# Making the projections, values and wo @ w1 pieces of an expert stage between its attention units, with fp32 q and k

## The chip, the cores and the metric

The kernel runs on one core of one Trainium2 chip, as one program. The metric is the device time of that core in microseconds (us). Five engines work beside each other, each through its own instructions in order: PE (TensorE) multiplies matrices, ACT (ScalarE) and DVE (VectorE) move and compute elementwise, POOL (GpSimd) computes elementwise too, and SP (SyncE) issues DMAs. They wait for one another on semaphores. PE writes to PSUM, of which there are eight banks of 512 fp32 columns: here `ps_s` has four, `ps_t` two, `ps_o` two.

## What is computed

Three stages one after the other, all in fp32: banded attention with 8 heads, a mixture of 4 expert attentions (causal, top 2 of 4 by gates), and a mixing layer with a two-layer MLP. B = 2, S = 768, model width 512, head width 64.

```python
def _moe_ref(x, w_gate, wq, wk, wv, wo):       # x: output of the first stage, [2, 768, 512]
    logits = x @ w_gate                        # gates of the top 2 of 4 experts
    for e in range(4):
        q, k, v = x @ wq[e], x @ wk[e], x @ wv[e]
        scores = scale * (q @ k.transpose(0, 2, 1))      # causal
        a = softmax(scores)
        out += gate_of(e) * (a @ v @ wo[e])
def _moe2_ref(x, U, V, w_ch1, w_ch2):
    h = x.transpose(0, 2, 1) @ U @ V
    u = x + h.transpose(0, 2, 1)
    return u + np.maximum(u @ w_ch1, 0.0) @ w_ch2
```

## The kernel before

The first stage (banded attention) ends some 117 us into the span, and its result lies transposed in `xh` and `xl`. A product that must be exact is made from split operands: `xh` is x rounded to the form fp32r, `xl` the rest, and `split_product` (line 985) issues three fp32r matmuls for each pair of operands (high by high, high by low, low by high). Products on plain fp32 tiles are single instructions in the code.

The expert stage works pair by pair: the two experts of a pair lie in the two halves of the 128 partitions, so `B * EP` = 4 pairs of (batch, expert pair). Each has six units, one for each block of 128 queries; `v` from 0 to 23 counts units, `i = v % 6` is the block, and a unit works on 128 * (i + 1) keys for each of its two heads. A unit goes through these steps:

- PE, `m_scores` (line 1130): scores into `ps_s`. q is held as high and low part side by side in 128 partitions (`mqs`), k as `mkh` and `mkl`, so two fp32r matmuls with 128 rows each make one head's scores.
- DVE, `m_attend` (line 655): adds the mask, takes the smallest negated score, writes `prob`.
- ACT, `m_exp` (line 460): the exponential and its sum. A softmax row is `prob`.
- DVE, `m_normalise` (lines 700 to 711): `seps`, `sinv`, `wgt` and the scaling of `prob`, two heads.
- PE, `m_transposes` (line 1146): transposes `prob` into the two banks of `ps_t`, up to four blocks a bank. For i of 4 or 5 a head takes two groups, so that the third and fourth group must wait until ACT has emptied a bank.
- ACT, `mevac` (line 517): copies them to `probT`.
- PE, `m_values` (line 1162): `probT` by `mv` into `ps_o`, which keeps all six blocks of a pair. ACT's `o_out` (line 525) takes it out in two pieces.

`project(pp)` makes k into `ps_t` and q into `ps_o` for a whole pair with 48 matmuls, at the fixed units 0, 6 and 12 (`PROJECT_AT`); ACT and DVE split the results (`project_hi`, `project_lo`), and SP copies the halves of k to the other partitions by DMA. `project_values` makes the values and gate logits of both batches, 12 blocks of 12 matmuls, before the first unit. The gates (`gates`, DVE lines 836 to 853) of batch 0 are made at unit 1 and those of batch 1 at unit 7.

After unit 23 comes a middle stage: transposes of the result (`natural`, line 1210), the mixing (`ranks` line 1237, `mix` line 1252), and `both_weights(0)` to `both_weights(7)`, the eight pieces of wo @ w1, each 24 matmuls of 256 columns. POOL splits w1 for them (lines 445 and 419). Then `hidden` and `whole` begin the MLP, which runs to the end of the program.

The order on every engine is written out in loops. On PE:

```python
            for v in range(M_UNIT + 1):
                if v + 2 < M_UNIT: m_scores(v + 2)
                if v and v % NT == 0: m_values(v - 1)
                if v in PROJECT_AT: project(PROJECT_AT[v])
                if v < M_UNIT: m_transposes(v)
                if v % NT: m_values(v - 1)
```

## Time and profile before

| | us |
|---|---|
| median of 3 runs (lowest, highest) | 522.91 (521.49, 524.48) |
| the profiled execution, own time | 521.91 |
| its span in the trace | 520.1 |
| first scores of the expert stage | 144.87 |
| first transpose of unit 0 | 156.23 |
| first transpose of the middle stage | 265.45 |
| first matmul of `hidden(0)` | 297.15 |

The last four are positions in the span, from its start. A matmul's record lasts longer than the time until the next may start: the records overlap, so the cost of a chain of matmuls is read from the distance of their starts. One fp32 matmul shows as two records on PE (line 1162: 168 in the code, 336 in the trace), a transpose as one.

### The profile page before, as it was taken

To read this page: it belongs to the slowest core of one execution; us is meant where nothing else is said; L and a number is where in the kernel's file an instruction comes from. 1 tells how busy PE (TensorE), PEld (TensorE's weight loads), DVE (VectorE), ACT (ScalarE), POOL (GpSimd) and SP (SyncE) were. 2 spreads that over 40 slices of the span, in tenths; PEclk is the share of its full clock that TensorE was granted. 3 is DMA by queue.
4 is the path that set the end of the run, shared out by engine and by line. 5 is a ranking of instruction groups with operands and counts; after the bars stand their busy time and mean duration, and the time that the engine had idled before them with its cause. 6 is when DMAs were issued, how large, how long until landed. Compare 5 with 4: busy or idle time off the path is not lost.

```text
span 520.1 us, 8734 instructions
## 1 busy us (share of the span) xinstructions
PE 483.1 (93%) x3368; PEld 420.2 (81%) x3368; DVE 228.5 (44%) x710; ACT 187.6 (36%) x485; POOL 80.2 (15%) x57
## 2 busy tenths in 40 slices
PE   2999999989996888978799999999999999999997
PEld 1888888869984776857589988888888788888886
DVE  3477766643479658375815512222222212222212
ACT  1676777733044557456833311111111211111112
POOL 0023300000005200050025201111122101111110
PEclk9999999988998999979999999999999999999999
DMA  6946333002015020130021101111111113211103
GB/s 224 288 120 202 113 113 113 1 1 62 1 27 164 33 61 2 32 112 1 2 82 42 39 23 41 42 42 40 42 42 41 42 38 84 81 62 42 40 1 121
DMA packets 20842, 34.54 MB, mean 66 GB/s; under 512 B 5216, under 2 KB 8160, under 8 KB 20800
## 3 DMA queue, kind: packets, MB, share of 16 engines
q1 hardware_dynamic: 20800, 33.97, 21.9%
q8 instruction: 27, 0.44, 0.3%
q14 instruction: 15, 0.12, 0.1%
HBM read 27.67 MB, written 3.15 MB: 59 GB/s over the span
## 4 chain that ended last, share of the span: by engine, by line
PE 84%; DVE 8%; ACT 3%; issue 3%; DMA 1%; SPq 0%; DVEq 0%; ACTq 0%
PE ps_s L985 25%; PE ps_o L985 16%; PE ps_t L985 13%; PE ps_o L1038 7%; PE ps_t L1019 5%; PE ps_o L1162 3%; PE ps_s L1005 3%; PE ps_t L1146 3%; DVE prob L655 3%; PE ps_s L1130 2%; PE ps_s L1004 2%; ACT prob L460 1%; PE ps_s L1002 1%; PE ps_o L1046 1%; ACT probT L517 1%
## 5 line engine op out<-in xcount | busy, mean ns | idle before, releaser
L610 ACT ACTIVATE hidh<-ps_o 128x768 fp32r<-128x768 f32 x32 | 26.0, 812 | 181.4 <-PE ps_o L985 181.4
L460 ACT ACTIVATE prob<-prob,smin 128x256 f32<-128x256 f32 (+3 forms) x144 | 77.2, 543 | 28.0 <-DVE smin L655 28.0
L968 DVE SCALAR_TENSOR_TENSOR hidl<-ps_o,hidh 128x768 fp32r<-128x768 f32 x32 | 30.6, 958 | 95.0 <-ACT hidh L610 95.0
L419 POOL TENSOR_TENSOR fl<-fraw,fh 128x512 fp32r<-128x512 f32 x32 | 41.3, 1291 | 177.6 <-DVE fh L897 177.6
L985 PE MATMUL ps_s<-hidh,fl 128*128 128x512 f32 x128 | 50.5, 394 | 0.0
L985 PE MATMUL ps_s<-hidl,fh 128*128 128x512 f32 x128 | 50.2, 392 | 0.0
L985 PE MATMUL ps_s<-hidh,fh 128*128 128x512 f32 x128 | 50.1, 391 | 0.0
L897 DVE CAST fh<-fraw 128x512 fp32r<-128x512 f32 x32 | 13.6, 426 | 71.5 <-PE ps_t L985 71.5
L985 PE MATMUL ps_o<-xl,w01h 128*128 128x256 f32 (+1 forms) x128 | 43.3, 338 | 0.0
L985 PE MATMUL ps_o<-xh,w01h 128*128 128x256 f32 (+1 forms) x128 | 43.2, 338 | 0.0
L985 PE MATMUL ps_o<-xh,w01l 128*128 128x256 f32 (+1 forms) x128 | 43.1, 337 | 0.0
L1146 PE MATMUL ps_t<-ident,prob 128*128 128x128 f32 x168 | 26.6, 293 | 16.3 <-DVE prob L711 8.2
L1146 PEld LDWEIGHTS ps_t<-ident,prob 128*128 128x128 f32 x168 | 19.6, 149 | 21.6 <-DVE prob L711 10.0
L1038 PE MATMUL ps_o<-vN,probT 128*128 128x64 f32 x224 | 37.0, 276 | 0.0
L985 PE MATMUL ps_t<-hidh,fh 128*128 128x256 f32 x128 | 36.1, 282 | 0.0
L985 PE MATMUL ps_t<-hidl,fh 128*128 128x256 f32 x128 | 36.0, 281 | 0.0
L985 PE MATMUL ps_t<-hidh,fl 128*128 128x256 f32 x128 | 35.7, 279 | 0.0
L469 ACT ACTIVATE probT<-ps_t 128x512 f32<-128x512 f32 (+1 forms) x48 | 25.4, 560 | 27.3 <-PE ps_t L1019 26.9
L655 DVE CUSTOM_DVE_ANT_0 prob<-ps_s,bias 128x256 f32<-128x256 f32 (+1 forms) x96 | 32.9, 397 | 3.5 <-PE ps_s L1005 3.1
L517 ACT ACTIVATE probT<-ps_t 128x512 f32<-128x512 f32 (+3 forms) x64 | 25.6, 448 | 23.8 <-PE ps_t L1146 23.6
L655 DVE CUSTOM_DVE_ANT_0 prob<-ps_s,causal 128x128 f32<-128x128 f32 (+5 forms) x48 | 28.0, 620 | 9.3 <-PE ps_s L1130 9.1
L1038 PEld LDWEIGHTS ps_o<-vN,probT 128*128 128x128 f32 x224 | 31.4, 196 | 0.0
(175 smaller groups left out, 1096.1 us busy)
## 6 DMA issues: line engine op xcount, KB each, us to landing
fraw<-in_w SPq DMA_DIRECT2D x32, 256.0 KB, 2.6
wraw<-in_w SPq DMA_DIRECT2D x8, 512.0 KB, 3.7
qT<-in_q SPq DMA_DIRECT2D x8, 384.0 KB, 3.2
kT<-in_k SPq DMA_DIRECT2D x8, 384.0 KB, 3.8
vN<-in_v SPq DMA_DIRECT2D x8, 384.0 KB, 4.8
out<-prob SPq DMA_DIRECT2D x12, 256.0 KB, 2.6
vB<-in_v SPq DMA_DIRECT2D x8, 192.0 KB, 5.0
mkh<-mkh SPq DMA_DIRECT2D x8, 192.0 KB, 2.6
```

What stands on the lines that cost most here:

```text
L419: return pool.tensor_tensor(lo, raw, hi.bitcast(F32), ALU.subtract)
L460: act.activation(prob_s, prob_s, ACT.Exp, bias=smin[:, col:col + 1], scale=-1.0, accum_out=ssum[:, col:col + 1]).then_inc(done, 1)
L469: act.activation(a_probT[u % 4][:, :, 0:w], ps_t[:, u % 2, 0:2 * w].rearrange("p (a n) -> p a n", a=2), ACT.Copy).then_inc(evac_done, 1)
L517: act.activation(probT[:, v % 2, par, j0 * P:j1 * P], ps_t[:, g % 2, 0:(j1 - j0) * P], ACT.Copy).then_inc(mevac_done, 1)
L610: act.activation(hidh[:, f % 2, :], ps_o[:, 0:S], ACT.Relu).then_inc(hidh_done, 1)
L655: dve.tensor_tensor_reduce(out=dst, in0=src, in1=mask, scale=-SCALE, scalar=3e38, op0=ALU.add, op1=ALU.min, accum_out=smin[:, col:col + 1] ...
L968: dve.scalar_tensor_tensor(hidl[:, f % 2, :], ps_o[:, 0:S], 0.0, hidh[:, f % 2, :].bitcast(F32), ALU.max, ALU.subtract).then_inc(hidl_done, 1)
L985: last = pe.matmul(dst, a, m, start=start and k == 0, stop=stop and k == n - 1, **kw)
L1005: last = pe.matmul(ps_s[:, s % 4, FIRST:2 * P], q, k[:, (i - 1) * P + FIRST:(i + 1) * P], start=True, stop=True)
L1019: last = pe.transpose(ps_t[:, u % 2, (n * par + j) * P:(n * par + j + 1) * P], a_prob[s % 8][:, j * P:(j + 1) * P], ident[:, :])
L1038: last = pe.matmul(ps_o[:, at:at + 64], a_probT[u % 4][:, par, n * P:(n + 1) * P], v, start=n == 0, stop=n == (i > 0), skip_group_check=True)
L1146: last = pe.transpose(ps_t[:, g % 2, (j - j0) * P:(j - j0 + 1) * P], m_prob[r % 6][:, j * P:(j + 1) * P], ident[:, :])
```

## The change

PSUM: `ps_o` no longer holds six blocks of a pair but three, in its first bank; the second bank becomes `ps_fill`, in which other products are made between the steps of the units. The table `FILL` says behind which step of which unit: place 0 is between transposes and scores of the unit two ahead, place 1 is after the values of the unit before. "p" are projections of pairs 1 to 3 (512 columns of k, 512 of q, the last 256 of both), "v" the values of batch 1, "w" the first five pieces of wo @ w1. The last three pieces, 5 to 7, stay in the middle stage. q and k are kept as fp32 tiles `mq`, `mk`: each head's scores are one fp32 matmul over its 64 partitions per piece of at most 512 keys, the two heads issued one after the other; `project_hi`, `project_lo` and the copies by DMA go. POOL works on w1 in halves, and its waits are on `fill_done`. The order of steps in a unit changes on PE, ACT and DVE.

```diff
+FILL = [(0, 0, "p", (1, "k")), (0, 1, "p", (1, "q")), (1, 0, "p", (1, "rest")), (1, 1, "v", NT), (2, 0, "v", NT + 1),
...
+        (9, 1, "p", (3, "q")), (12, 1, "p", (3, "rest")), (14, 1, "w", 0), (15, 1, "w", 1), (18, 0, "w", 2),
+        (19, 1, "w", 3), (20, 1, "w", 4)]
+W1_IN_FILL = 5
+GATES_1_AT = 10
@@ SP
-            for pp in range(B * EP):
-                for half, ready in ((mkh, qk_hi), (mkl, qk_lo)):
...
+            for j in range(W1P):
+                load_w1(j)
@@ POOL
-                if j < 3:
-                    pool.wait_ge(qk_done, 4)
...
+                if j == 0:
+                    pool.wait_ge(fill_done, fill_of("v", 2 * NT - 1) + 1)
+                elif j < W1S:
+                    pool.wait_ge(fill_done, fill_of("p", (3, "rest")) + 1)
                 else:
-                    pool.wait_ge(w01_done, j - W1S + 1)
+                    pool.wait_ge(fill_done, fill_of("w", j - W1S) + 1)
+                for f in range(2):
+                    pool.tensor_copy(hi[:, :, f, :], w1_raw(j)[:, :, f, :]).then_inc(w1h_done, 1)
+                for f in range(2):
+                    pool.wait_ge(w1h_done, 2 * j + f + 1)
+                    lo_of(w1_raw(j)[:, :, f, :], hi[:, :, f, :], lo[:, :, f, :]).then_inc(w1l_done, 1)
@@ ACT
+            take_queries()
+            m_exp(0)
+            m_exp(1)
+            gates_exp(0)
+            for v in range(M_UNIT + 2):
+                if v >= 2 and (v - 2) % 3 == 2:
+                    o_out(v - 2)
+                fill_hi(v - 1, 1)
+                if v < M_UNIT:
+                    mevac(v)
+                fill_hi(v, 0)
+                if v + 2 < M_UNIT:
+                    m_exp(v + 2)
+                if v == GATES_1_AT:
+                    gates_exp(1)
@@ DVE
+                    dve.wait_ge(fill_done, n + 1)
+                    if kind == "v":
+                        dve.tensor_copy(mv[:, x // NT, x % NT, :], ps_fill[:, 0:256]).then_inc(v_out, 1)
+                        dve.tensor_copy(logit[:, x, :], ps_fill[:, 256:260]).then_inc(v_out, 1)
+                    elif x[1] == "rest":
+                        dve.tensor_copy(mk[:, x[0], HI], ps_fill[:, 0:256]).then_inc(k_out, 1)
+                        dve.tensor_copy(mq[:, x[0], HI], ps_fill[:, 256:512]).then_inc(q_out, 1)
+                    elif x[1] == "k":
+                        dve.tensor_copy(mk[:, x[0], LO], ps_fill).then_inc(k_out, 1)
...
+            m_attend(0)
+            m_attend(1)
+            gates(0)
+            m_normalise(0)
+            for v in range(M_UNIT + 1):
+                fill_take(v - 1, 1)
+                if v + 1 < M_UNIT:
+                    m_normalise(v + 1)
+                fill_take(v, 0)
+                if v + 2 < M_UNIT:
+                    m_attend(v + 2)
+                if v == GATES_1_AT:
+                    gates(1)
@@ PE, scores
-                            for keys, first in ((mkh, True), (mkl, False)):
-                                last = pe.matmul(ps_s[:, score_banks(r)[0] + k, 0:z - cols.start],
-                                                 mqs[:, slot, par, i * P:(i + 1) * P],
-                                                 keys[:, slot, par, cols.start:z], start=first, stop=not first)
+                for k, a, z in pieces:
+                    for par in range(2):
+                        half = slice(64 * par, 64 * par + 64)
+                        last = pe.matmul(ps_s[:, score_banks(2 * v + par)[0] + k, 0:z - a],
+                                         mq[half, pp, i * P:(i + 1) * P], mk[half, pp, a:z], start=True, stop=True)
@@ PE, units
-            project(0)
+            project_first()
             pe.wait_ge(woT_lo, 2)
-            project_values()
-            m_scores(0)
-            m_scores(1)
+            for n in range(NT):
+                if n == 2:
+                    m_scores(0)
+                    m_scores(1)
+                project_values(n)
             for v in range(M_UNIT + 1):
+                if v < M_UNIT:
+                    m_transposes(v)
+                fill(v, 0)
                 if v + 2 < M_UNIT:
                     m_scores(v + 2)
...
+                if v:
                     m_values(v - 1)
-                if v in PROJECT_AT:
-                    project(PROJECT_AT[v])
...
+                fill(v, 1)
@@ PE, middle stage
-            both_weights(0)
-            both_weights(1)
+            last_weights(5)
             ranks(0)
             natural(1)
-            both_weights(2)
+            last_weights(6)
             mix(0)
-            both_weights(3)
+            last_weights(7)
             ranks(1)
-            both_weights(4)
             mix(1)
-            for j in range(5, W1P):
-                both_weights(j)
```

The first place is PE at the head of the expert stage. `wv_h` with `xh` are values, `mkh`/`mk` scores, `wqk_h` projections, `ident` transposes. Before, from the last block of values to the first transpose:

```order
L985 MATMUL ps_o<-wv_h,xh 128x260 [waits v_out]
...
L1130 MATMUL ps_s<-mkh,mqs 128x128 [waits qk_dup,qk_lo]
...
L1130 MATMUL ps_s<-mkh,mqs 128x384 [waits m_sub]
...
L985 MATMUL ps_t<-xh,wqk_h 128x512 [waits v_out]
...
L985 MATMUL ps_o<-xh,wqk_h 128x512 [waits v_out]
...
L1146 MATMUL ps_t<-ident,prob 128x128 [waits m_norm,qk_lo]
```

And with the change, from the last block of values of batch 0 to the second filling:

```order
L1000 MATMUL ps_t<-wv_h,xh 128x260 [waits v_out]
...
L1199 MATMUL ps_t<-ident,prob 128x128 [waits m_norm,v_out]
L1199 MATMUL ps_t<-ident,prob 128x128 [waits m_norm]
L1000 MATMUL ps_o<-xh,wqk_h 128x512 [waits a_xl,v_out]
...
L1183 MATMUL ps_s<-mk,mq 128x384 [waits m_sub]
L1183 MATMUL ps_s<-mk,mq 128x384
L1000 MATMUL ps_o<-xh,wqk_h 128x512 [waits k_out]
```

The first transpose, which waits for normalised rows (`m_norm`), now stands ahead of the projection of pair 1 and ahead of the scores of unit 2, right behind the values.

The second place is PE at the end of the middle stage, from `mix(0)` on; `vmix` is `mix`, `umix` is `ranks`, and `woT_h` are pieces of wo @ w1. Before:

```order
L1252 MATMUL ps_t<-vmix,t 128x512 [waits nat_act,nat_dve,wl_done,t3_dve]
...
L1237 MATMUL ps_o<-nat,umix 96x256 [waits sum_done,nat_dve,nat_act]
L1237 MATMUL ps_o<-nat,umix 96x256 x5
L985 MATMUL ps_s<-wqk_h,woT_h 128x256 [waits w01l_done,w1l_done]
...
L1252 MATMUL ps_t<-vmix,t 128x512 [waits sum_done,t3_dve]
```

With the change:

```order
L1295 MATMUL ps_t<-vmix,t 128x512 [waits nat_act,nat_dve,wl_done,t3_dve]
...
L1280 MATMUL ps_o<-nat,umix 96x256 [waits sum_done,nat_dve,nat_act]
L1280 MATMUL ps_o<-nat,umix 96x256 x5
L1295 MATMUL ps_t<-vmix,t 128x512 [waits sum_done,t3_dve]
```

The piece of wo @ w1 between `ranks(1)` and `mix(1)` is gone, as are the three between `mix(1)` and `hidden(0)`.

## Rows read from the trace of the kernel before

**Rows 1.** The page, parts 1 and 2: PE's share, its clock in 40 slices
```profile
PE 483.1 (93%) x3368; PEld 420.2 (81%) x3368; DVE 228.5 (44%) x710; ACT 187.6 (36%) x485; POOL 80.2 (15%) x57
...
PEclk9999999988998999979999999999999999999999
```

**Rows 2.** Stretches: start:end, length, busy PE, PEld, DVE, ACT, POOL, clock, DMA
```profile
156.20:246.20 90.00, 75.41 (x571) 60.65 (x572) 61.42 (x180) 50.10 (x128) 17.05 (x10) 0.92 0.21 58
246.20:265.40 19.20, 15.12 (x146) 11.90 (x145) 11.09 (x37) 14.45 (x39) 0.00 (x0) 1.00 0.01 1
265.40:297.20 31.80, 31.75 (x249) 30.30 (x250) 14.57 (x21) 10.51 (x18) 12.82 (x8) 1.00 0.19 59
```

**Rows 3.** The chain that ended last: start, time taken, engine, tile, line
```profile
182.83 4.37 PE ps_t L985 x24
187.19 4.17 PE ps_o L985 x24
```

**Rows 4.** Timeline of PE, units 21 to 23: start, time, then idle before
```profile
252.38 0.50 PE L1130 MATMUL ps_s<-mkh,mqs 128*128 128x512 f32 x1
...
253.90 1.03 PE L1146 MATMUL ps_t<-ident,prob 128*128 128x128 f32 x8
254.87 0.88 PE L1162 MATMUL ps_o<-probT,mv 128*64 128x128 f32 x12
257.01 0.76 PE L1146 MATMUL ps_t<-ident,prob 128*128 128x128 f32 x5 [1.27 <-DVE prob L711]
258.44 0.74 PE L1146 MATMUL ps_t<-ident,prob 128*128 128x128 f32 x5 [0.67 <-ACT probT L517]
...
262.35 2.62 PE L1162 MATMUL ps_o<-probT,mv 128*64 128x128 f32 x44
265.45 1.09 PE L1210 MATMUL ps_t<-ident,o 128*128 128x128 f32 x8 [0.48 <-ACT o L525]
```

**Rows 5.** Timeline of PE, first stage: fp32 scores of two units, 64-partition halves
```profile
95.26 0.93 PE L1002 MATMUL ps_s<-kT,qT 64*128 64x128 f32 x8
96.12 0.33 PE L1019 MATMUL ps_t<-ident,prob 128*128 128x128 f32 x1
```

**Rows 6.** The chain that ended last, last two value blocks to unit 0's rows
```profile
142.17 2.88 PE ps_o L985 x24
...
150.24 0.48 DVE prob L711 x2
```

**Rows 7.** A stretch at the low clock, columns as in Rows 2
```profile
165.00:171.00 6.00, 5.79 (x25) 4.75 (x26) 5.53 (x15) 2.37 (x7) 4.63 (x3) 0.50 0.55 178
```

**Rows 8.** Timeline of PE ahead of that stretch, with its idle time before
```profile
164.10 0.55 PE L1146 MATMUL ps_t<-ident,prob 128*128 128x128 f32 x3 [3.02 <-DVE prob L711]
```

**Rows 9.** Timeline of DVE: two scalings beside POOL's work, two without
```profile
161.46 3.69 DVE L711 TENSOR_SCALAR prob<-prob,wgt 128x384 f32<-128x384 f32 x2
...
172.60 1.02 DVE L711 TENSOR_SCALAR prob<-prob,wgt 128x640 f32<-128x640 f32 x2
```

**Rows 10.** Timeline of POOL, splitting w1
```profile
160.37 1.04 POOL L445 CAST xh<-wraw 128x1024 fp32r<-128x1024 f32 x1 [96.51 <-DMA wraw<-in_w]
161.49 2.34 POOL L419 TENSOR_TENSOR xl<-wraw,xh 128x1024 fp32r<-128x1024 f32 x1
```

**Rows 11.** The chain that ended last, end of the middle stage
```profile
279.28 0.35 PE ps_t L1252 x2
...
282.83 2.59 PE ps_o L1237 x12
...
288.97 8.18 PE ps_s L985 x72
```

**Rows 12.** Timeline of DVE there: split of batch 0, small split of `t3`
```profile
284.37 1.82 DVE L930 TENSOR_TENSOR xl<-o,xh 128x768 fp32r<-128x768 f32 x2
286.22 0.42 DVE L917 TENSOR_TENSOR t<-ps_o,t 32x256 fp32r<-32x256 f32 x1
```

**Rows 13.** Timeline of ACT there
```profile
285.45 0.38 ACT L569 ACTIVATE t<-ps_o 96x256 fp32r<-96x256 f32 x1 [1.72 <-PE ps_o L1237]
```

319 lines of the change are left out of this document (144 added, 175 removed).

## The prediction, made before the changed kernel had run

> **What bounds the kernel now.** PE is busy for 93% of the span [rows 1], so I read first where it is not. The clock in 40 slices has two dips inside the expert stage, and the stretches show the rest. In the 90 us from 156.2 to 246.2, which hold most units, PE works only 75.4, at a clock of 0.92 on average; the last units add 4.1 us without work, which makes 18.7 [rows 2]. The middle stage after them is full, 31.75 of 31.8 us [rows 2]. So what lies in the middle stage costs its own time, and what lies between units can be had for less, up to those 18.7 us and the low clock. The last six units have no projection among them and show the bare rhythm: 246.2 to 265.4, 19.2 us, ACT busy 14.45 of it, PE 15.1, DVE 11.1 [rows 2]. No engine is full there; PE waits for a normalised row (1.27 us) and for ACT's emptying of a transpose bank (0.67 us) [rows 4]. The bound is a chain through all three engines, of which PE has the largest part.
>
> **PE's own work in the units, with the change.** I price each step by the distance of starts at full clock, which includes what a change of shape costs.
> - Transposes: 8 take from 253.90 to 254.87, 0.121 us each [rows 4]; 168 make 20.3. Unchanged.
> - Values of `m_values`: 44 records from 262.35 take 2.62 with the end of the last, 0.059 each [rows 4]; 336 make 19.7. Unchanged.
> - Scores. Before, unit 23 takes 252.38 to 253.90, 1.52 us for 768 keys of two heads [rows 4]. Now it is fp32 on halves of the partitions. The nearest rows are the first stage's: two units with 128 and 256 keys, 8 records, from 95.26 to 96.12, 0.86 us for 3 blocks of 128 [rows 5]. Less some 0.11 us per unit for the start this is 0.213 per block. The 84 blocks of 24 units make 17.9, and 24 starts 2.6: 20.5, and 19.6 without units 0 and 1, which come before the loop. At 1.52 against 6 x 0.213 + 0.11 = 1.39 the change gives 0.1 us in a long unit, some 3 us in all.
> - Fillings. A projection of a pair is 4.37 + 4.17 = 8.54 us [rows 3], three are 25.6. Two blocks of values take 2.88 [rows 6], so the six of batch 1 make 8.6. A piece of wo @ w1 takes 2.73, as three take 8.18 [rows 11], say 2.8 with a start; five make 14.0. With some 0.15 us more for each of 14 further starts: 50.3.
>
> Sum 109.9. All this was PE work before too; it only changes place. The projections and values leave the places ahead of and between units, 14.0 us of pieces leave the full middle stage.
>
> **What PE must wait for in the units.** In a unit of five or six blocks the transposes wait once for ACT: 257.01 to the values at 259.11 is 2.1 us for 10 transposes worth 1.2 [rows 4]. The new order puts nothing into this gap either, so 8 units x 0.9 = 7.2. The filling bank is a single one: where a filling follows another after less than about 0.9 us of other work, PE waits for DVE's copy (six such places, some 0.3 each, 1.8). Units without a filling after long scores can still wait for the softmax, above all 21 to 23, where ACT must finish the exponentials of unit 23 ahead of emptying the banks of unit 22 (1.9); and `gates(1)` stands between two attends on DVE at unit 10, some 1 us. With POOL's interference (below) I take 3.5 for these, bounds 0 and 9.
>
> **The head of the stage: a wait that was hidden.** Before, unit 0 can't be transposed until DVE has taken the last values, made two attends and the gates, and scaled the rows (150.24) [rows 6]. `project(1)`, 8.5 us, lay over that. Now the transposes of unit 0 stand ahead of the first filling, so PE stands still. Before, twelve blocks of 1.44 end at 145.05 [rows 6]; the six that go are 8.6, and scores 0 and 1, now among the six that stay, are 0.8 (0.86 by [rows 5]), so the values end at 137.2; by the same chain, from 145.05 to the first scaled row at some 150.5, the first transpose starts at 142.6. Queued behind it on PE are the filling of k, the scores of unit 2 and all that follows. That is 5.4 us idle, and the clock goes with it: after an idle time of 3.02 us [rows 8] the trace shows the low level (0.50, 1.2 GHz instead of 2.4) for at least the 6 us of [rows 7], which lose 3.0. Here part of the low time falls into the idle time itself; I take 2.7 (bounds 2 and 3.3, the latter for a few tenths beyond the 6 us).
>
> **The sum for the units.** 142.6 + 109.9 + 7.2 + 1.8 + 3.5 + 2.7 + 0.5 for the last copy out (ACT, 0.48 [rows 4]) = 268.2 for the first transpose of the middle stage. It was 265.45 [rows 4]. So the units end 2.7 us later although six values' worth of time went from their head: the 14.0 of the pieces have come in and are only partly hidden. A second way to the same place: six units at the bare rhythm of 19.2, four times 76.8, with 50.3 of fillings simply put in between, 2.7 of clock, and the start of 142.6 give 272.4; that is the case in which a filling hides nothing. The sum above says 4 us are hidden.
>
> **The middle stage.** It loses five pieces, 14.0 us. Some of them were cover. Before, `mix(0)` at 279.28 is followed by a piece, `ranks(1)`, a piece, `mix(1)`, and three pieces of 8.18 [rows 11]. Now `mix(1)` stands right behind `ranks(1)`, which it needs by way of ACT's copy (0.38) and DVE's split (0.42), and DVE's queue has the split of batch 0 (1.82) ahead of that [rows 12, 13]. Laid out from `mix(0)` = 0: piece 7 to 3.5, `ranks(1)` to 6.1, DVE's two sums done by 3.2, its split of batch 0 from about 5.2 to 7.1, the small split to 7.5, `mix(1)` at 7.6 to 8.3. Then `hidden(0)`, which needs `ps_o`, waits until DVE has added both halves of batch 1 (0.91 each, the price of the two 768-column splits in [rows 12]): 10.0. PE's own work in this is 6.8, so 3.2 us are laid bare, and the stage gives 14.0 - 3.2 = 10.8 (bounds 9.5 and 12.5). From `hidden(0)` on, nothing changes; the DVE copies for the first fillings of the MLP lie under `whole(0)`.
>
> **Other edits.** The DMA copies of k's halves, `project_hi` and `project_lo` go: ACT saves its copies of q and k and DVE its splits of them (half of [rows 12]'s 1.82 is the nearest price, 0.91 each), and DVE gets copies of a like size from the filling bank. They count only through the waits above. POOL's halves: while POOL ran the 2.34 us subtraction and its like, two scalings of 384 columns took DVE 3.69 us, against 1.02 for two of 640 with no such work beside them [rows 9, 10]; so POOL's work on w1 (1.04 + 2.34 = 3.4 us a piece) holds up DVE. In the units POOL now has seven pieces instead of five, each instruction half as long. DVE has slack under a filling, none in 13, 16, 17, 21 and 22; this is 0 to 4 us of the 3.5 above. 
>
> **Sum.** `hidden(0)` moves by +2.7 - 10.8 = -8.1 us. The profiled execution took 521.91 of its own time, so 513.8; the median of the runs is 1.0 above it, so 514.8.
>
> **Rivals.**
> 1. *Better hiding* (0.2): softmax chains are never late and the clock recovers early. Without the 3.5 and 1.8 and with 2.0 for the clock the gain is 14.1: 508.8; this case spans 506 to 510.5. For it: PE is then simply the longest chain, at 17 us per six units without fillings against some 14.5 of ACT. Against: the wait of 1.27 us for DVE in [rows 4].
> 2. *The fillings hide little* (0.18): the units end at 272 to 277, by the second way above or with another dip of the clock of 3.2 us, since units 10 and 11 or 21 to 23 have idle time close together. 518 to 523.
> 3. *Slower: the two heads' fp32 scores don't run side by side* (0.06). The mechanism is that PE starts them in separate halves of its rows. If 512 columns, or the wait between the heads on `msub_done`, kept them apart, each would cost its full streaming time and 17.9 us come on top: 533. It decides from less than half of the overlap on (8.1 of 17.9). Against: in [rows 5] eight records take 0.86 us where each alone has 0.3 to 0.4 busy, but these are of at most 256 columns. The rule against the change is in the Trainium skill, "FP8 and Floating Point Precision", TensorE Precision Notes: true fp32 takes four passes through the array. By it alone scores would need twice the streaming of the split form, which gives this rival's 533; [rows 5] agrees with four passes of 128 columns, since 3 blocks for two heads need 0.64 us when the heads overlap, and shows that the halves pay them back.
> 4. *It does the same but the head of the stage and the clock take all* (0.03), 524 to 526: two low stretches more and softmax waits at their upper bound.
>
> **How the numbers follow.** The forecast, 510.5 to 518, has 0.53. A measurement of this kernel can tell about 0.5%, 2.6 us: faster means below 520.3. Faster: 0.53 + 0.2 + 0.11 of rival 2 = 0.84. Same, 520.3 to 525.5: 0.07 of rival 2 and 0.02 of rival 4, 0.09. Slower: 0.06 + 0.01 = 0.07. The range 507 to 522 leaves out a bit of rival 1, the end of rival 2, and rivals 3 and 4.
>
> **What would show it.** PE idle for over 5 us between the last value and the first transpose, near 137 to 142.6, with the clock at 0.50 after it. Scores of a unit with 768 keys: starts 1.3 to 1.5 us apart from the next step. The first transpose of the middle stage near 268 (260 to 277), `hidden(0)` near 289, with two waits of over 1 us on DVE ahead of `mix(1)` and `hidden(0)`. POOL's instructions about half as long. It would be wrong if the scores' records of two heads follow one another, or if the low clock appears more than once in the units.

## The result, and the profile after

The change makes the kernel slower: 529.82 us median of 4 runs (528.79 to 533.4) against 522.9, ratio 1.0144 with a 95% interval of 1.0088 to 1.02. The interval lies wholly above 1, but the loss is under 2%. The forecast was 514.8. The ratios here leave disturbed runs out, the medians do not.

Page of the kernel after, parts 1 and 2, as [rows 1]:

```profile
PE 485.3 (92%) x3368; PEld 412.6 (78%) x3368; DVE 224.0 (42%) x707; ACT 175.9 (33%) x470; POOL 82.9 (16%) x73
...
PEclk9999999989889999989979999999999999999999
```

Stretches after, as [rows 2]: the units in two parts, from unit 0's first transpose, then the middle stage up to `hidden(0)`:

```profile
143.10:248.20 105.10, 94.74 (x715) 72.70 (x715) 62.30 (x202) 46.44 (x127) 18.36 (x20) 0.96 0.08 26
248.20:282.50 34.30, 27.99 (x248) 22.41 (x247) 17.45 (x44) 15.63 (x40) 10.91 (x12) 0.90 0.05 16
282.50:303.70 21.20, 18.27 (x129) 16.24 (x129) 9.77 (x14) 7.51 (x13) 0.00 (x0) 1.00 0.08 26
```

The middle stage went from 31.8 to 21.2 us. The units take 139.4 instead of 109.2 us, so they end at 282.5 where 268.2 was forecast. These 14.3 us are nearly the whole miss: the profiled execution took 529.46 us where 513.8 was forecast, 15.7 more, and another 1.1 lie behind `hidden(0)`.

Timeline of PE after, as [rows 4, 8]: the head, one step with scores of 512 keys, and the two waits of unit 22 (start, time, [idle before <- who ended it]):

```profile
137.27 0.28 PE L1000 MATMUL ps_t<-wv_h,xl 128*128 128x260 f32 x1
143.07 0.66 PE L1199 MATMUL ps_t<-ident,prob 128*128 128x128 f32 x2 [5.52 <-DVE prob L716]
...
254.27 1.13 PE L1183 MATMUL ps_s<-mk,mq 64*128 64x512 f32 x4
255.33 0.44 PE L1214 MATMUL ps_o<-probT,mv 128*64 128x128 f32 x4
...
269.22 0.77 PE L1199 MATMUL ps_t<-ident,prob 128*128 128x128 f32 x5 [1.66 <-DVE prob L716]
273.48 1.30 PE L1199 MATMUL ps_t<-ident,prob 128*128 128x128 f32 x5 [3.50 <-ACT probT L517]
```

The head came as forecast: PE idle 5.52 us (forecast 5.4), first transpose at 143.07 (142.6). Unit 22 waits 1.66 and 3.50 us where [rows 4] have 1.27 and 0.67. The stretches behind the head, as [rows 7]:

```profile
144.00:146.00 2.00, 2.00 (x6) 1.61 (x5) 0.24 (x1) 0.04 (x1) 0.00 (x0) 0.50 0.04 8
146.00:148.00 2.00, 2.00 (x6) 1.53 (x5) 0.00 (x0) 0.00 (x0) 0.00 (x0) 0.53 0.00 0
148.00:150.00 2.00, 2.00 (x9) 0.98 (x9) 1.34 (x4) 0.05 (x1) 0.00 (x0) 1.00 0.00 0
```

Timeline of DVE after at unit 14's normalising, as [rows 9]: the sum's epsilon, its inverse, the weight, and two scalings of 384 columns.

```profile
220.38 0.61 DVE L705 TENSOR_SCALAR seps<-ssum 128x2 f32<-128x2 f32 x1
221.03 0.17 DVE L707 RECIPROCAL sinv<-seps 128x2 f32<-128x2 f32 x1
221.23 0.98 DVE L711 TENSOR_TENSOR wgt<-sinv,gate 128x2 f32<-128x2 f32 x1
222.25 2.07 DVE L716 TENSOR_SCALAR prob<-prob,wgt 128x384 f32<-128x384 f32 x2
```

And POOL at that time, as [rows 10]:

```profile
219.81 1.17 POOL L452 CAST wqk_h<-wraw 128x512 fp32r<-128x512 f32 x2 [20.71 <-PE ps_o L1000]
220.93 2.48 POOL L424 TENSOR_TENSOR wqk_l<-wraw,wqk_h 128x512 fp32r<-128x512 f32 x2
```

POOL waits for the end of a filling; DVE takes that filling and then normalises, and PE stands behind it with the next transposes. So three of POOL's eight splits of w1 start within 1.2 us of a normalising (219.81, 232.33 and 258.96). Four others still reach into one with their end, and the first, at 195.42, meets none.

ACT's waits in the units after (total, times, longest); before, the wait for `smin` was 6.2 us in 4 times:

```profile
ACT prob L468 <- DVE smin L660: 54.2, 20, 5.9
ACT probT L517 <- PE ps_t L1199: 18.7, 16, 2.9
```

### The profile page after: what moved, and what is told of

Its sections match the earlier page's. It is cut to its first block, busy times and chain, and to the rows that moved or that the text cites. A ratio compares the mean times of both kernels' runs of the same rounds, so it can differ in the third digit from the quotient of the medians.

```text
span 527.7 us, 8744 instructions
## 1 busy us (share of the span) xinstructions
PE 485.3 (92%) x3368; PEld 412.6 (78%) x3368; DVE 224.0 (42%) x707; ACT 175.9 (33%) x470; POOL 82.9 (16%) x73
## 4 chain that ended last, share of the span: by engine, by line
PE 84%; DVE 8%; ACT 4%; issue 2%; DMA 1%; SPq 0%; DVEq 0%; ACTq 0%
PE ps_o L1000 22%; PE ps_s L1000 22%; PE ps_t L1000 11%; PE ps_o L1053 7%; PE ps_t L1034 4%; PE ps_s L1183 3%; PE ps_o L1214 3%; PE ps_s L1020 3%; PE ps_t L1199 2%; PE ps_s L1019 2%; ACT prob L468 2%; PE ps_s L1017 1%; PE ps_o L1061 1%; DMA kpos<-in_kpos 1%; DVE prob L660 1%
## 5 line engine op out<-in xcount | busy, mean ns | idle before, releaser
L1199 PE MATMUL ps_t<-ident,prob 128*128 128x128 f32 x168 | 25.9, 288 | 20.1 <-ACT probT L517 10.1
L1000 PE MATMUL ps_o<-xh 128*128 128x512 f32 (+1 forms) x96 | 32.5, 339 | 1.6 <-DVE o L944 1.6
L1000 PE MATMUL ps_o<-xl,xh 128*128 128x512 f32 (+1 forms) x96 | 32.6, 339 | 0.0
L1000 PE MATMUL ps_o<-xh,xl 128*128 128x512 f32 (+1 forms) x96 | 32.3, 336 | 0.0
L517 ACT ACTIVATE probT<-ps_t 128x512 f32<-128x512 f32 (+3 forms) x64 | 25.2, 445 | 18.9 <-PE ps_t L1199 18.7
```

The source lines that it names most:

```text
L517: act.activation(probT[:, v % 2, par, j0 * P:j1 * P], ps_t[:, g % 2, 0:(j1 - j0) * P], ACT.Copy).then_inc(mevac_done, 1)
L1000: last = pe.matmul(dst, a, m, start=start and k == 0, stop=stop and k == n - 1, **kw)
L1199: last = pe.transpose(ps_t[:, g % 2, (j - j0) * P:(j - j0 + 1) * P], m_prob[r % 6][:, j * P:(j + 1) * P], ident[:, :])
```

## The experiments

All edit the kernel after unless said otherwise. "Gain" is the ratio of the kernel after less that of the run, times 523 us. The kernel after was measured in four executions of one session, so a gain is uncertain by 3 to 5 us (e15: 6), and the 3.3 of e4 and the loss of 2.6 in e10 are hardly or not clear of that. "Stage on" is, in the profile, the time from the first projection to the end of the span, less the same of the kernel after (409.3 us; before: 401.7). That first projection starts at 118.35 to 118.75 us in most profiles, but at 116.2 (e1) and 116.4 (e11), and at 121.4 (e12, e13), though nothing ahead of it was edited; "stage on" is free of that. It is one execution for each kernel, and blank for e16 and e19, whose profiled executions took 11.8 and 7.8 us more than their medians.

| run | edit | median us | ratio to before (95%) | gain | stage on |
|---|---|---|---|---|---|
| after | | 529.82 | 1.0144 (1.0088, 1.02) | 0 | 0 |
| e1 | POOL's split of w1 cut to 4 columns of 128 | 523.36 | 0.998 (0.9939, 1.0022) | 8.6 | -5.2 |
| e2 | DVE takes w pieces behind normalising | 527.02 | 1.0058 (1.0031, 1.0085) | 4.5 | -3.1 |
| e3 | filling and scores ahead of the first transposes | 526.51 | 1.0065 (1.0033, 1.0097) | 4.1 | -4.9 |
| e4 | all w pieces in the middle stage | 527.35 | 1.0081 (1.006, 1.0102) | 3.3 | -1.7 |
| e5 | kernel before, q and k in fp32 alone | 519.85 | 0.9912 (0.988, 0.9945) | 12.1 | -9.1 |
| e7 | exponentials of i = 5 behind the copies | 545.94 | 1.0418 (1.0358, 1.0478) | -14.3 | +16.2 |
| e8 | POOL's steps behind the normalising | 521.88 | 0.9963 (0.9932, 0.9995) | 9.5 | -6.7 |
| e9 | e2, e3, e7 and e8 together | 536.53 | 1.0242 (1.0166, 1.0318) | -5.1 | +5.1 |
| e10 | scores ahead of transposes on PE, takes of place 0 later | 533.9 | 1.0194 (1.0122, 1.0266) | -2.6 | +4.8 |
| e11 | e2, e3 and e8 together | 516.56 | 0.9872 (0.9802, 0.9941) | 14.2 | -10.4 |
| e12 | e11, last piece behind `mix(1)` | 519.68 | 0.9928 (0.9893, 0.9963) | 11.3 | -12.4 |
| e13 | e12, scores ahead of transposes (e10) in place of e3 | 523.42 | 0.9995 (0.9957, 1.0033) | 7.8 | -8.0 |
| e14 | e10, and attending ahead of normalising on DVE | 522.67 | 0.999 (0.9952, 1.0028) | 8.1 | -4.5 |
| e15 | DVE's part of e14 alone | 562.66 | 1.0776 (1.0669, 1.0883) | -33 | +33.3 |
| e16 | e14 with e8 and the first filling ahead | 520.17 | 0.9925 (0.9884, 0.9966) | 11.5 | |
| e17 | e14 with e4 | 519.46 | 0.9916 (0.9885, 0.9946) | 11.9 | -8.8 |
| e18 | e11 with e14's order from unit 12 | 523.47 | 1.0021 (0.9992, 1.0051) | 6.4 | -7.1 |
| e19 | e11, piece 4 in the middle stage too, piece 7 behind `mix(1)` | 517.49 | 0.9895 (0.9844, 0.9946) | 13.0 | |

### e1 and e8: POOL beside the normalising

e1 leaves most of POOL's split of w1 out, so its output is not the layer's:

```diff
-                    pool.tensor_copy(hi[:, :, f, :], w1_raw(j)[:, :, f, :]).then_inc(w1h_done, 1)
+                    pool.tensor_copy(hi[:, :, f, 0:4], w1_raw(j)[:, :, f, 0:4]).then_inc(w1h_done, 1)
...
-                    lo_of(w1_raw(j)[:, :, f, :], hi[:, :, f, :], lo[:, :, f, :]).then_inc(w1l_done, 1)
+                    lo_of(w1_raw(j)[:, :, f, 0:4], hi[:, :, f, 0:4], lo[:, :, f, 0:4]).then_inc(w1l_done, 1)
```

> The changed kernel with POOL's split of w1 cut to 4 of 128 columns of each block (the rest of the split w1 is left over from earlier tiles, so the output isn't the reference's). Everything else, each wait too, is unchanged. In the trace of the changed kernel DVE's normalising steps take some 9 us more from 219 to 275 than they do without POOL beside them (seps 1.28 instead of 0.17, wgt 0.99 instead of 0.16), and each stands on the chain that ended last. Theory P (POOL's collision with DVE is the main new cost): 6 to 10 us less than the changed kernel, 520 to 524. Theory O (the order is the cost: DVE takes a piece of wo @ w1 ahead of the next normalising step, and must wait for PE and ACT for it): the chain stays, 0 to 3 us less.

e8 keeps all the work and only says when each step may start:

```diff
+POOL_AT = [(9, 10, 11, 12), (14, 14, 14, 15), (16, 16, 16, 17), (18, 18, 18, 19), (20, 20, 20, 20), (21, 21, 22, 22),
+           (23, 23, 23, 23), (23, 23, 23, 23)]
...
+                    pool.wait_ge(mnorm_done, 2 * (POOL_AT[j][f] + 1))
                     pool.tensor_copy(hi[:, :, f, :], w1_raw(j)[:, :, f, :]).then_inc(w1h_done, 1)
...
+                    pool.wait_ge(mnorm_done, 2 * (POOL_AT[j][2 + f] + 1))
```

> The changed kernel with each of POOL's steps of splitting w1 told to wait until the normalising of a given unit is done, so that it runs beside DVE's steps that read PSUM and not beside the normalising. All the work is kept. Theory P (what stretched the normalising is that POOL's steps start with it, worth 8.6 us where POOL's work was cut away): the three sums of the normalising steps fall back by 5 us or more and the time is 3 to 8 us under the changed kernel, 522 to 527. Theory P2 (the two hinder each other wherever POOL's steps are put): sums fall by under 2 us and the time is within 1.5 us of the changed kernel.

e1 gained 8.6 us (5.2 from the stage on) and e8 9.5 (6.7), with POOL's work whole; e8's is above its range of 3 to 8. Groups by line, DVE in the units, after (count | busy us, mean ns of one | idle before):

```profile
L705 DVE TENSOR_SCALAR seps<-ssum 128x2 f32<-128x2 f32 x23 | 9.0, 392 | 7.0 <-ACT prob L468 6.9
L711 DVE TENSOR_TENSOR wgt<-sinv,gate 128x2 f32<-128x2 f32 x23 | 6.2, 270 | 0.8
```

The same of e8:

```profile
L709 DVE TENSOR_SCALAR seps<-ssum 128x2 f32<-128x2 f32 x23 | 4.0, 175 | 7.0 <-ACT prob L472 6.9
...
L715 DVE TENSOR_TENSOR wgt<-sinv,gate 128x2 f32<-128x2 f32 x23 | 3.7, 160 | 0.8
```

And e8's DVE at the same normalising of unit 14:

```profile
220.68 0.16 DVE L709 TENSOR_SCALAR seps<-ssum 128x2 f32<-128x2 f32 x1
...
221.07 0.16 DVE L715 TENSOR_TENSOR wgt<-sinv,gate 128x2 f32<-128x2 f32 x1
221.26 0.75 DVE L720 TENSOR_SCALAR prob<-prob,wgt 128x384 f32<-128x384 f32 x2
```

These steps took 0.61, 0.98 and 2.07 us beside POOL and take 0.16, 0.16 and 0.75 without it. POOL now runs beside the attending, which reads PSUM and lasts as long as ever: 0.68 us for 512 keys in both traces. Theory P held, P2 fell. The expected fall of 5 us or more in the sums over the 24 units is 8.9: `seps` 9.2 to 4.2, `wgt` 6.4 to 3.9, the scalings (48 at their mean) 23.0 to 21.6.

Not all of that is new with the change. In the kernel before the same three sums are 5.7, 6.6 and 24.6, so they are stretched by 7.2 us there too: [rows 9] show 3.69 us for two scalings, and PE's wait of 3.02 in [rows 8] is for these rows. No run puts POOL's steps behind the normalising in the kernel before, so e8 shows what POOL costs the kernel after, not what the change added.

### e2 and e3: the takes and the head

```diff
 e2, DVE:
-                fill_take(v - 1, 1)
+                if v - 1 < 14:
+                    fill_take(v - 1, 1)
                 if v + 1 < M_UNIT:
                     m_normalise(v + 1)
+                if v - 1 >= 14:
+                    fill_take(v - 1, 1)
 e3, PE:
+                if v == 0:
+                    fill(0, 0)
+                    m_scores(2)
                 if v < M_UNIT:
                     m_transposes(v)
```

> The changed kernel, but DVE takes the pieces of wo @ w1 of place 1 (units 14, 15, 19, 20) behind the normalising step of the same turn instead of ahead of it. Theory O: that step no longer waits for PE's piece and ACT's copy of it; four places at 1 to 2 us each, 4 to 7 us less than the changed kernel. Theory P: POOL starts its next split at the end of the same piece, so a normalising step moved ahead of it escapes a part of the collision too, but the attend and the next steps fall under it: 1 to 3 us less.

> The changed kernel with the first filling (512 columns of k of pair 1) and the scores of unit 2 ahead of the transposes of unit 0 on PE. In the trace PE idles 5.52 us there and then works at half clock until about 147.5. If that idle time is a real cost of the change: the filling's 2.8 us and the scores' 0.8 lie in it, the idle time falls to about 2 us and the low clock may go: 4 to 7 us less than the changed kernel, 523 to 526. If the time is given back later because ACT and DVE are the bound of the first units: under 2 us.

Both landed in their ranges by ratio (4.5 and 4.1 us, each uncertain by over 3), e2 lower in the profile. For e2 the take of a piece of wo @ w1, which must wait for ACT's copy of it (0.60 us) and then takes 0.69, no longer stands ahead of the rows that PE waits for. For e3, 4.1 of the 5.5 us idle at the head are had by letting PE make the first filling there.

### e4, e14, e15 and e17: the order of the steps

e4 takes the five pieces out of the table (`W1_IN_FILL = 0`) and puts all eight where the kernel before had them.

> The changed kernel without the five pieces of wo @ w1 among the fillings: all eight are made in the middle stage in the order of the kernel before; projections and values stay fillings, q and k stay fp32, POOL's halves stay. My forecast counted a piece in a unit at its 2.8 us and 4 us hidden in all. If the units have no room for them (the changed kernel took 65.9 us from the start of unit 12 to the middle stage, against 38.4 at the bare rhythm of the kernel before plus 2.8 for its one projection), then the units end 18 to 22 us earlier and the middle stage takes 10.5 longer: 8 to 11 us less than the changed kernel, 519 to 522, faster than the kernel before by 1 to 4. If instead the pieces are hidden as forecast and the loss comes from the projections or the fp32 scores: 2 to 8 us more than the changed kernel.

It missed: 3.3 us where 8 to 11 were expected. The units end 13.4 us earlier (269.1), but the middle stage is 11.7 longer again. What was odd is that its units 18 to 23, with no filling among them, took 25.0 us where [rows 2] have 19.2 for the same six. Timeline of DVE in e4: the end of one attending, the normalising, and both again for the next unit.

```profile
254.04 0.08 DVE L663 DVE_READ_ACCUMULATOR2_ANT smin<- 128x1 f32 x1
255.18 0.17 DVE L708 TENSOR_SCALAR seps<-ssum 128x2 f32<-128x2 f32 x1 [1.05 <-ACT prob L467]
...
258.46 0.08 DVE L663 DVE_READ_ACCUMULATOR2_ANT smin<- 128x1 f32 x1
259.68 0.17 DVE L708 TENSOR_SCALAR seps<-ssum 128x2 f32<-128x2 f32 x1 [1.13 <-ACT prob L467]
```

DVE attends unit v+1, waits over 1 us for ACT's exponentials of that same unit, normalises it, and only then attends v+2. The kernel before attended v+2 first and normalised v+1 behind it, under which the exponentials were made. e14 restores that order on DVE and the scores' place on PE (ahead of the transposes); e15 restores DVE's alone, e10 PE's alone. In e10 and e14 ACT also copies a filling of place 0 behind the exponentials instead of ahead of them, and in e10 DVE takes it behind the attending, so e10 is not PE's part and nothing else.

```diff
 DVE (e14, e15):
                 fill_take(v - 1, 1)
+                if v + 2 < M_UNIT:
+                    m_attend(v + 2)
                 if v + 1 < M_UNIT:
                     m_normalise(v + 1)
                 fill_take(v, 0)
-                if v + 2 < M_UNIT:
-                    m_attend(v + 2)
 PE (e10, e14):
+                if v + 2 < M_UNIT:
+                    m_scores(v + 2)
                 if v < M_UNIT:
                     m_transposes(v)
                 fill(v, 0)
-                if v + 2 < M_UNIT:
-                    m_scores(v + 2)
```

> The changed kernel with the scores of unit v+2 ahead of the transposes of unit v on PE at every unit, as the kernel before had them (there they stood at the head of the step; the change put them behind the transposes and the first filling). DVE and ACT take them in the same order. Theory Q (the place of the scores is what leaves the unfilled units at 25.0 us for six against 19.4 before, because the next attend starts only when the transposes have got their normalised rows): 5 to 10 us under the changed kernel, 520 to 525. Theory R (with fillings the pace is set by DVE's and POOL's steps, the place of the scores matters at the head alone): 3 to 5 us, 525 to 527. If moving them makes the transposes later by the scores' own time: over 530 us.

> The changed kernel with the order of the kernel before: on PE the scores of unit v+2 stand ahead of the transposes of unit v, and on DVE the attending of unit v+2 stands ahead of the normalising of unit v+1 (the change has the normalising first, so that each normalising waits for the exponentials of the attending just before it). Theory L (this swap on DVE took a unit of slack away; the chain in the unfilled units runs attend, exponentials, normalising, attend without a step in between): 518 to 524 us. Theory M (with fillings between them the order makes no difference, POOL and the takes do): 527 to 532.

> The changed kernel with the swap on DVE alone; the scores stay behind the transposes on PE. Theory L: 520 to 527 us, if the scores of v+2 are done early enough; if the attending now waits for scores that stand behind transposes that wait for the normalising behind it, PE and DVE take turns and it is 532 or more. Theory M: 527 to 532.

> The run with all pieces of wo @ w1 in the middle stage (e4, where the units 18 to 23 without any filling took 25.0 us against 19.4 before) with the order of the kernel before on PE and DVE. Theory L: these units fall to 19 to 21 us, and the time to 519 to 523. Otherwise they stay at 24 to 26 us and the time at 526 to 528.

Each half alone is a loss (e15 33 us; e10 2.6, which is not clear of noise, but 4.8 in the profile from the stage on), both together a gain of 8.1. In e10 the third branch came (over 530 us), and theories Q and R fell. Theory L holds for e14 and e17; for e15 its second branch came: DVE now waits for scores that stand behind transposes on PE, which wait for a normalising behind that attending. Waits of e15:

```profile
DVE prob L660 <- PE ps_s L1183: 55.1, 22, 6.2
```

ACT's waits in e14, where the kernel after had 54.2 us for `smin`: ACT now waits for PE, and a wait for `smin` is not among its waits in the units any more.

```profile
ACT probT L517 <- PE ps_t L1199: 61.6, 32, 8.5
```

The cleanest proof is e17 against e4, the same work without fillings and, as the zeros show, without POOL. The stretch of units 18 to 23, e4:

```profile
244.10:269.10 25.00, 19.00 (x176) 13.49 (x174) 12.30 (x41) 13.97 (x37) 0.00 (x0) 0.93 0.00 1
```

and e17:

```profile
241.20:262.00 20.80, 16.83 (x173) 12.09 (x171) 12.31 (x41) 13.56 (x35) 0.00 (x0) 1.00 0.01 1
```

25.0 falls to 20.8 us: PE's idle time from 6.0 to 4.0, and its busy time by 2.2, at a granted clock of 1.00 instead of 0.93. DVE of e17 at the same place, with 0.20 us of waiting where e4 has 1.05 and 1.13:

```profile
252.08 0.17 DVE L708 TENSOR_SCALAR seps<-ssum 128x2 f32<-128x2 f32 x1
...
253.89 0.17 DVE L708 TENSOR_SCALAR seps<-ssum 128x2 f32<-128x2 f32 x1 [0.20 <-ACT prob L467]
```

### e7 and e9: the exponentials' place, a wrong track

PE's 3.50 us ahead of 273.48 end with ACT's copy, and the exponentials of the next unit stand ahead of that copy on ACT. e7 puts them behind it where i = 5; e9 adds e2, e3 and e8.

```diff
                 if v < M_UNIT:
                     mevac(v)
+                if v < M_UNIT and v % NT == 4:
+                    m_exp(v + 1)
                 fill_hi(v, 0)
-                if v + 2 < M_UNIT:
+                if v + 2 < M_UNIT and v % NT != 3:
                     m_exp(v + 2)
```

> The changed kernel with ACT's order altered at four places: the exponentials of the fifth-to-sixth block row (unit v+2 with i = 5) stand behind the copies of the transposes of unit v+1, where they stood ahead of them. Theory S (the new order of the steps, with the exponentials two units ahead standing ahead of the next unit's copies, costs PE 2 to 3.5 us at each such unit): 2 to 6 us less than the changed kernel, 524 to 528. Theory N (DVE is what is late at these places; what ACT wins at the copies, DVE pays in waiting for the exponentials before the next normalising): within 1.5 us of the changed kernel, 528 to 531.

> The changed kernel with four repairs together: the first filling and the scores of unit 2 ahead of the first transposes; pieces of wo @ w1 taken by DVE behind the normalising; the exponentials of i = 5 behind the copies; POOL's steps behind the normalising. If the causes add (4.1 and 4.5 us measured alone, 3 to 8 and 2 to 6 expected of the other two): 514 to 519 us, under both kernels. If they are one wait seen from several sides: 521 to 525.

Both theories of e7 fell, it lost 14.3 us. So did both of e9 (514 to 519, 521 to 525), at 536.53. With DVE's order as it is, the next normalising waits for just these exponentials, and everything on DVE with it. Waits of e7:

```profile
DVE seps L707 <- ACT prob L468: 19.3, 11, 4.0
PE ps_t L1201 <- DVE prob L718: 18.5, 7, 5.5
```

Those were 6.9 and 9.9 us after. The copy was where the wait ended, not what caused it. e9 has e7's edit too and is 19 us behind e11, which differs from it by that edit alone.

### e5: the fp32 scores alone

In the kernel before, q and k become fp32 tiles with one copy each, the halves and their transfers go, and the scores are those of the kernel after.

> The kernel before with one part of the change alone: q and k stay fp32 (one ACT copy of q, one DVE copy of k, no halves and no transfers for them; the two heads' scores side by side, one instruction where there were two). Projections, values, wo @ w1 and the order of the units stay. The theory that the fp32 scores cost PE nothing that is seen and only take DVE, ACT and queue work away: 515 to 522 us (the waits for the split halves at the units 0, 6, 12 and 18 go, some 1 to 2 us each). The theory that the loss of the change sits in the fp32 scores themselves (rival 3 of the prediction): 526 us or more.

4.6 us under the kernel before by ratio, and in the profile `hidden(0)` starts 1.5 us earlier. So this part is a gain, and the rest of the change, against e5, loses 12.1 us.

### e11 to e13, e16, e18, e19: do the causes add?

> The changed kernel with three of the four repairs: POOL's steps behind the normalising, the first filling and the scores of unit 2 ahead of the first transposes, DVE's takes of the pieces behind the normalising. The exponentials stay where the change has them, since moving them cost 16 us. If the causes add (8.0, 3.3 to 4.1 and 4.5 us alone): 512 to 515 us. If POOL's hindrance and the takes are one wait seen twice: 517 to 519.

> The changed kernel with the order of the kernel before on PE and DVE, POOL's steps behind the normalising, and the first filling ahead of the first transposes. If the order and POOL are causes of their own and add: 510 to 515 us, under the run with three repairs (516.6). If they are one: 517 to 521.

e11 is faster than both kernels: 516.56 us, ratio 0.9872 (0.9802 to 0.9941). Some 2 us of that lie ahead of the stage, where its profile starts the first projection at 116.4. From the stage on it gains 10.4 of the 14.7 that e2, e3 and e8 gained singly: they overlap by a third, and the time lies between the two expectations (512 to 515, 517 to 519). The order and POOL's place overlap too: 8.1 and 9.5 alone, 11.5 together with the filling ahead (e16), where 510 to 515 us was expected if they add and 517 to 521 if they are one: it took 520.17.

e18 adds e14's order from unit 12 on to e11.

> The run with three repairs, and from unit 12 on, where fillings are sparse, the order of the kernel before as well (scores ahead of transposes on PE, attending ahead of normalising on DVE). Theory L adds to POOL's: the slack matters where no filling covers the softmax, 1.5 to 4 us under the run with three repairs, 512.5 to 515. If POOL and the takes had only become visible because the order left no slack, and are gone now: within 1 us of it, 515.5 to 517.5.

Both expectations missed: 6.4 instead of 14.2 us. Its PE waits twice over 2 us (2.23 and 2.26) for a take by DVE, e11's never; timeline of PE:

```profile
231.08 0.39 PE L1011 MATMUL ps_o<-wqk_h,woT_h 128*128 128x256 f32 x1 [2.23 <-DVE xl L889]
```

The take that e2 put behind the normalising is, in this order, behind the attending too, and the next filling waits for its bank. So the two repairs get in each other's way as written.

```diff
 e12, PE, middle stage:
             mix(0)
-            last_weights(7)
             ranks(1)
             mix(1)
+            last_weights(7)
```

> The run with three repairs, and the last piece of wo @ w1 (2.6 us on PE) moved behind the second mixing product, where PE waited 3 us for the sums. Theory T (the wait and the low clock after it, 4 of 8 us at 0.50 in two of the runs, are what the piece covered before the change): 3 to 5 us under the run with three repairs. If the sums and their halves are late for another reason: within 1 us of it.

> The run with three repairs and the tail, but with the scores ahead of the transposes at every unit in place of the first unit alone. Theory Q: 3 us or more under the run with three repairs and the tail. Theory R: within 1.5 us of it.

> The run with three repairs, with the fifth piece of wo @ w1 (table entry of unit 20) taken out of the fillings: pieces 4 to 6 stand where 5 to 7 stood in the middle stage, and piece 7 behind the second mixing product, where PE waits 2 to 3 us. If a piece among the last units costs its own time there (2.6 to 3 us) and nothing behind the mixing product: 1.5 to 3 us under the run with three repairs. If it is hidden among the units: 1 to 2 us above it.

The medians say e12 lost 3 us against e11; the profile says otherwise from the stage on (2.0 us gained). The 5 us between the two first projections lie in the first stage. PE of e12 and of e11 there, eight transposes of the same step:

```profile
24.90 1.97 PE L1041 MATMUL ps_t<-ident,prob 128*128 128x128 f32 x8
```

```profile
21.34 1.09 PE L1041 MATMUL ps_t<-ident,prob 128*128 128x128 f32 x8
```

In the middle stage itself the moved piece laid another wait bare, PE of e12 at `ranks(1)` and `mix(1)`:

```profile
284.97 4.18 PE L1291 MATMUL ps_o<-nat,umix 128*96 128x256 f32 x12 [2.53 <-DVE o L951]
290.07 0.62 PE L1306 MATMUL ps_t<-vmix,t 96*128 96x512 f32 x2 [0.93 <-DVE t L944]
```

`ranks(1)` takes 4.18 us instead of 2.75, at a clock of 0.56. The middle stage of e12, then of e11:

```profile
270.60:293.70 23.10, 19.64 (x128) 16.83 (x129) 10.14 (x15) 7.73 (x12) 1.76 (x2) 0.93 0.08 23
270.10:291.20 21.10, 18.19 (x128) 16.13 (x129) 9.71 (x14) 7.47 (x13) 0.00 (x0) 1.00 0.08 26
```

So the edit made the middle stage 2.0 us longer, and theory T fell. What e12 has gained from the stage on lies in the units, which it does not touch: 125.0 us instead of 128.9, with a granted clock of 1.00 instead of 0.96. e13 again shows scores first without DVE's part as a loss (4.4 us against e12 from the stage on, 3.5 by ratio), and both its theories fell. e19 is e11 within its interval: one piece more or less among the units is neither gain nor loss that could be told.

## Why the prediction was wrong

Right, step by step:
- The head: 5.52 us idle, transposes at 143.07, clock 0.50 until about 147.5. By e3 it was worth 4.1. But the low clock comes twice more in the units, from about 226 to 230 and from 270.6 to 277.9, which the prediction named as a sign of being wrong.
- The scores: two heads side by side. A step with 512 keys takes 254.27 to 255.33, 1.06 us, against 4 x 0.213 + 0.11 = 0.96 as priced. Rival 3 did not happen, and e5 shows the fp32 part as a gain of 4.6 us, where I had some 3. Of the rule in the Trainium skill ("FP8 and Floating Point Precision", TensorE Precision Notes), four passes for true fp32, this trace shows that the halves side by side pay them back at 512 columns as well.
- The middle stage: 21.2 us, forecast about 21. Its end, timeline of PE, as [rows 11]:

```profile
297.01 2.75 PE L1280 MATMUL ps_o<-nat,umix 128*96 128x256 f32 x12
301.04 0.62 PE L1295 MATMUL ps_t<-vmix,t 96*128 96x512 f32 x2 [1.28 <-DVE t L937]
301.49 0.52 PE L1295 MATMUL ps_o<-vmix,t 96*128 96x512 f32 x2
303.67 0.47 PE L1000 MATMUL ps_o<-xh 128*128 128x512 f32 x1 [1.65 <-DVE o L944]
```

  `mix(1)` is 7.6 us behind `mix(0)` (293.46), `hidden(0)` 10.2: the two bare waits of over 1 us are there.

Wrong: the units' end. The forecast had 109.9 us of PE's own work, 13.0 idle (7.2 + 1.8 + 3.5, and 0.5 for the last copy) and 2.7 for the clock. The trace, read in stretches of half a microsecond, with the clock counted only where PE works, has these:

| units | length | PE idle | lost to the clock | PE's own work |
|---|---|---|---|---|
| forecast | 125.6 | 13.0 | 2.7 | 109.9 |
| after | 139.4 | 16.7 | 6.2 | 116.5 |
| before | 109.2 | 18.7 | 5.9 | 84.6 |
| e8 | 130.3 | 10.4 | 3.5 | 116.4 |
| e14 | 133.3 | 12.1 | 3.9 | 117.3 |

So the 14.3 us are 3.7 of idle time, 3.5 of clock, 6.6 of own work and 0.5 for the later start. Two steps of the prediction failed.

**The first failed step is the term of 3.5 us** for softmax waits and POOL, bounds 0 and 9, and with it the reading under the 7.2 beside it, "The new order puts nothing into this gap either". PE's waits for ACT's copies (10.1 us) and for normalised rows and scores' banks (4.4 and 0.8) are 15.3 us, where 7.2 + 3.5 = 10.7 were forecast; the filling bank took 0.7 of its 1.8. The clock goes with the waits: its last low stretch begins inside the idle 3.50 us of unit 22, and 2.7 us became 6.2. Both repairs, e8 and e14, shorten idle time and low clock and leave PE's own work as it is. In the end fillings covered 1.7 us of the 24.6 that the kernel before idles and loses to the clock in its units; the forecast had 8.9. Two things were missed.
1. *The order on DVE.* The diff shows `m_normalise(v + 1)` ahead of `m_attend(v + 2)`, and the kernel before had them the other way round. I priced the instructions, which are the same, and took the bare rhythm of 19.2 us per six units as given. It had become 25.0 (e4); with the order back it is 20.8 (e17). Even the "second way", meant for fillings that hide nothing, rested on the old rhythm, and so did rival 2. By e14 the order is worth 8.1 us.
2. *When POOL starts.* I had the price per collision right ([rows 9, 10]) and gave POOL 0 to 4 us, as if its steps fell at random. Their wait is on the event that also starts DVE's take and the normalising behind it, so seven of the eight splits meet a normalising. By e8 that is 9.5 us, by e1 8.6. The Trainium skill ("SBUF — State Buffer", SBUF: two separate sides) has an exclusive lock between the two engines, which the one that starts first holds for its whole instruction; on DVE's side only steps in a 2-port mode take it, or steps with two SBUF inputs against a POOL step that reads SBUF. The trace agrees: `seps` takes 0.61 us in place of 0.16 and ends at 220.99 with POOL's copies (220.98), `wgt` takes 0.98 in place of 0.16 and ends with POOL's first subtraction; `sinv`, with one input, keeps its 0.17 between them, while POOL works. Whether `seps` is a step of that kind no row tells. No run has POOL's instructions whole in this kernel, so what halving them did is not shown.

**The second failed step is the sum of PE's own work**, 109.9 us, measured 116.5. It is not a cost of the change. By step, without idle time and at full clock, transposes take 22.5 instead of 20.3, values 21.9 instead of 19.7, scores 21.6 instead of 19.6; the fillings take 50.4, as forecast (50.3). The kernel before has 22.2 and 21.7 for its transposes and values. The prices came from rows of many instructions of a kind in [rows 4], and what is missing fits some 0.1 us at each of the 24 starts; the same sum made for the kernel before would have shown it.

Where the expected gain went: e17, with the old order, gives 519.46 us, and e5, with neither fillings nor a new order, 519.85. Projections and values between the units thus brought next to nothing over the fp32 part, as far as e17 shows. They had been cover ahead of the units ([rows 6]), and the 5.5 us at the head are what is paid for moving them. For the pieces of wo @ w1: 13.4 us of units for 11.7 of middle stage (e4).

What stays open: how the loss divides between order and POOL, since each repair alone brings back nearly the time of before; how much of POOL's share the kernel before pays too; and whether e11 can be joined with the old order once the take in e18 stands elsewhere; that was not tried.

## What to carry to other kernels

When steps of a loop over several engines change places, write for each engine which iteration's result it waits for, before and after: a swap of two steps that cost the same can take away the one iteration of slack under which another engine's work lay. Swap on all engines or on none; half of it was worse than either order on DVE (e15), and on PE (e10) no better. Where a background engine disturbs another, look at which event lets it start: a wait on a later event kept all its work and gave back as much as leaving most of it out. And before a sum of prices is trusted for the new kernel, make the same sum for the old one and hold it against its trace.

## What the runs showed of the hardware

- **The first stage differs between profiles.** The same instructions ahead of the edited part ended 116.2 to 121.4 us into the span. In e12 eight transposes take 1.97 us, the pace of the rows at a clock of 0.50 (273.48 above: five in 1.30), in e11 1.09, with a granted clock of 1.00 shown for both. Stretch of e12, then of e11:

```profile
17.00:27.00 10.00, 10.00 (x51) 8.62 (x50) 4.03 (x22) 5.66 (x20) 0.00 (x0) 1.00 0.98 283
```

```profile
17.00:27.00 10.00, 9.86 (x89) 8.27 (x89) 6.57 (x34) 8.28 (x30) 0.00 (x0) 1.00 0.96 283
```

  51 matmuls against 89 in the same 10 us. e11 leaves the slow pace at about 16 us, the kernel after at 21 and e12 at 27. Each kernel has one trace, so whether the kernel or the single execution decides this is not shown. It is up to 5 us, twice what the measurement can tell, and comparing from a landmark behind it is safer.
- **The clock does not always fall after the same idle time.** Around the end of the middle stage the kernel after, PE 0.35 us busy in the first two:

```profile
302.00:304.00 2.00, 0.35 (x3) 0.32 (x3) 2.00 (x4) 1.29 (x2) 0.07 (x1) 1.00 0.00 0
304.00:306.00 2.00, 2.00 (x13) 1.81 (x12) 2.00 (x2) 0.40 (x1) 1.87 (x1) 1.00 0.00 0
```

  and e8 at the same place:

```profile
292.00:294.00 2.00, 0.80 (x4) 0.43 (x4) 1.52 (x2) 0.53 (x1) 0.00 (x0) 0.92 0.00 0
294.00:296.00 2.00, 1.55 (x4) 1.29 (x5) 2.00 (x4) 1.16 (x2) 1.28 (x1) 0.50 0.00 0
```

  e8 ran the first 6 us or so of the MLP at 0.50 and lost nearly 3 us there, after the same steps on PE; nothing here shows why one fell and the other did not.
- **DVE beside POOL.** `seps` (two columns) takes up to 1.28 us beside POOL's split instead of 0.17, `wgt` about 1.0 instead of 0.16. The reciprocal between them keeps 0.17 us in every unit, and so do steps that read PSUM (0.68 us for 512 keys either way). Reading and writing SBUF alone is thus not what makes a step wait.
